# A 448-byte spacer in front of the second layer's split weights

## The edit

One array of 112 float32 elements per partition, 448 bytes, is declared and never used. All that is declared after it, the attention arrays and `w2_hi` and `w2_lo`, moves up by 448 bytes. `w2_hi` and `w2_lo` then begin 128 bytes beyond a multiple of 512 bytes; before they began 64 bytes further within the 512, at 192. `acc`, `x_hi`, `x_lo`, `raw_w`, `w1_hi`, `w1_lo`, `hid`, `h_hi` and `h_lo` stay where they were, all at 128 beyond a multiple of 512: their sizes are whole multiples of 512 bytes. No instruction is added or taken away.

```diff
         cf_sb = sb("cf_sb", [P, KC + P])
         gam, idf = cf_sb[:, 0:KC], cf_sb[:, KC:]
         zero = sb("zero", [P, KC])
+        pad_w2 = sb("pad_w2", [P, 112])
```

## The program it belongs to

```python
# q, k, v: (4 batches, 8 heads, 576 tokens, 64); heads 0-3 local mask, 4-7 strided mask
scores = where(mask, q @ k.T / 8, -1e9);  x = softmax(scores) @ v      # -> (2304, 512)
# layer 1: w_gate, w_val (512, 1536), w_out (1536, 512)
xn = x / sqrt(mean(x*x) + 1e-6) * rms_g
x = (silu(xn @ w_gate) * (xn @ w_val)) @ w_out
# layer 2: w_in (512, 2048), w_out (2048, 512)
h = x @ w_in;  r = maximum(h, 0.0);  out = (r * r) @ w_out
```

## The kernel as it stood

| what | value |
|---|---|
| median time, 3 runs | 990.41 us |
| span of the profiled execution | 991.2 us |
| TensorE matmul (PE) busy | 965.8 us, 97%, 4984 matmuls |
| TensorE weight load (PEld) busy | 808.3 us, 82%, beside the matmuls |
| VectorE (DVE) busy | 568.2 us, 57% |
| ScalarE (ACT) busy | 346.9 us, 35% |
| GpSimd (POOL) busy | 297.0 us, 30% |
| chain of waits that ended last | PE 84% |

### Its profile

How to read it: one execution, slowest core, us unless ns; L and a number is a source line. 1 busy time by engine, 2 the same in 40 slices (tenths; PEclk the granted TensorE clock), 3 DMA queues, 4 the chain that set the end, 5 groups by cost and what they waited for, 6 DMA issues and landing times.

```text
span 991.2 us, 15325 instructions
## 1 busy us (share of the span) xinstructions
PE 965.8 (97%) x4984; PEld 808.3 (82%) x4984; DVE 568.2 (57%) x1040; ACT 346.9 (35%) x642; POOL 297.0 (30%) x222
## 2 busy tenths in 40 slices
PE   7989999999999999899999999999999999999998
PEld 5868878878888888688888888888888888888886
DVE  6865557756567555768555555545454545444444
ACT  4743344434345333344222342323222222323221
POOL 2544344634436555356333341010102020202000
PEclk9999999999999999999999999999999999999999
DMA  7613323242332223222222220010101010100013
GB/s 215 194 50 104 113 66 101 100 119 83 110 116 87 78 83 96 96 74 64 64 63 63 74 86 0 1 42 1 42 0 42 0 42 0 42 0 1 0 67 124
DMA packets 35641, 67.10 MB, mean 68 GB/s; under 512 B 3984, under 2 KB 4880, under 8 KB 35600
## 3 DMA queue, kind: packets, MB, share of 16 engines
q1 hardware_dynamic: 35168, 66.17, 21.4%
q10 hardware_dynamic: 432, 0.43, 0.2%
HBM read 61.86 MB, written 4.72 MB: 67 GB/s over the span
## 4 chain that ended last, share of the span: by engine, by line
PE 84%; DVE 4%; DMA 3%; issue 3%; POOL 2%; ACT 2%; SPq 1%; DVEq 0%; ACTq 0%; POOLq 0%
PE bank L541 75%; PE bank L456 3%; PE bank L480 3%; DMA raw_w<-weights 2%; POOL w_lo L336 2%; PE bank L468 1%; DVE acc L1010 1%; ACT w_hi L773 1%; PE bank L453 1%; PE bank L491 1%; DVE hid L990 1%; DVE acc L930 1%; DMA k_sb<-kT 1%; ACT h_hi L768 0%; PE bank L510 0%
## 5 line engine op out<-in xcount | busy, mean ns | idle before, releaser
L336 POOL TENSOR_TENSOR w_lo<-raw_w,w_hi 128x512 fp32r<-128x512 f32 x176 | 234.6, 1358 | 566.7 <-ACT w_hi L773 566.7
L541 PE MATMUL bank<-x_hi,w_hi 128*128 (+2 forms) x800 | 299.7, 375 | 1.6 <-POOL x_lo L364 1.6
L541 PE MATMUL bank<-x_hi,w_lo 128*128 (+2 forms) x800 | 295.9, 370 | 0.0
L541 PE MATMUL bank<-x_lo,w_hi 128*128 (+2 forms) x800 | 295.8, 370 | 0.0
L541 PE MATMUL bank<-h_hi,w_hi 128*128 128x512 f32 (+1 forms) x560 | 209.0, 373 | 7.0 <-DVE acc L1010 4.8
L541 PE MATMUL bank<-h_lo,w_hi 128*128 128x512 f32 (+1 forms) x560 | 207.9, 371 | 0.0
L541 PE MATMUL bank<-h_hi,w_lo 128*128 128x512 f32 (+1 forms) x560 | 207.8, 371 | 0.0
L1010 DVE TENSOR_TENSOR acc<-bank,acc 128x512 f32 (+2 forms) x360 | 207.4, 628 | 0.7 <-PE bank L541 0.7
L763 ACT ACTIVATE act_sb<-bank 128x512 f32<-128x512 f32 (+1 forms) x140 | 77.2, 551 | 289.7 <-PE bank L541 289.5
L541 PEld LDWEIGHTS bank<-x_hi,w_hi 128*128 128x128 f32 x800 | 150.8, 189 | 27.2 <-issue 1.8
L541 PEld LDWEIGHTS bank<-x_hi,w_lo 128*128 128x128 f32 x800 | 150.6, 188 | 27.2
(11 more groups left out here) (52 smaller groups left out, 546.0 us busy)
## 6 DMA issues: line engine op xcount, KB each, us to landing
raw_w<-weights SPq DMA_DIRECT2D x176, 256.0 KB, 2.9
q_sb<-qT SPq DMA_DIRECT2D x16, 288.0 KB, 3.2
k_sb<-kT SPq DMA_DIRECT2D x32, 144.0 KB, 3.9
out<-acc SPq DMA_DIRECT2D x4, 1024.0 KB, 4.5
v_sb<-v_local SPq DMA_DIRECT2D x8, 390.0 KB, 4.8
v_sb<-v_strided SPq DMA_DIRECT2D x8, 325.0 KB, 4.1
out<-acc SPq DMA_DIRECT2D x2, 256.0 KB, 3.1
mask_sb<-consts_bf ACTq DMA_DIRECT2D x1, 224.0 KB, 4.2
```

Of the source, the lines that this page charges most:

```text
L336: nc.gpsimd.tensor_tensor(lo, raw_w[:, i, :], hi.bitcast(F32), ALU.subtract).then_inc(w_split[i], 1)
L541: mm = nc.tensor.matmul(ps[:, 0:width], w[:, col:col + P], x, start=(first and p == 0), stop=(last and p == 2), skip_group_check=True)
```

## A guess before measuring

The prediction took TensorE to bound the kernel in layer 2, through the distance between matmul starts. Its terms summed as 990.4 - 10.2 + 2.6 + 0.2 = 983.0 us; it forecast 983.5 us, range 979.5 to 991.5 us.

## Timing with the edit

The kernel now needs 0.75% less time.

The kernel after took 982.91 us (median of 6 runs, 981.70 to 984.55), against 989.98 us of the kernel before in 6 runs. The ratio is 0.9925, with a 95% interval of 0.9907 to 0.9942: 7.1 us less. The profiled execution went from 991.2 to 982.6 us.

A forecast was written before the change was run, and what follows sets the result against it.

The forecast's parts named there:

- Its own sum: Whole kernel: 990.4 - 10.2 + 2.6 + 0.2 = 983.0 us, all on the path that sets the end.
- The two signs: Layer 2 at layer 1's pace: a wide matmul gains 6.7 ns, a narrow one loses 6.7 ns.
- a gain of 10.2 us on the wide matmuls: Layer 2: 1536 wide matmuls each 6.7 ns cheaper at layer 1's pace, 10.2 us gained.
- a loss of 2.6 us on the narrow ones: Layer 2: 384 narrow matmuls each 6.7 ns dearer at layer 1's pace, 2.6 us lost.
- The last term: Layer 2, after narrow matmuls: six wide ones at 230 ns before the pace returns; 8 such places cost 0.2 us.
- The cause as named: Layers 1 and 2: the weights' address within 512 bytes sets matmul cost, 128 against 192, 6.7 ns per matmul.
- The strongest rival: Layer 2: something else sets the pace; wide stay 233.3 ns, narrow rise to 120 ns, 993 us; no separate chance given.

## Review

### Why the prediction was right

**The main cause.** How far apart two neighbouring matmuls start in layer 2 depends on how far its weights lie from x and h in SBUF, counted within 256 bytes. The change brought that distance from 64 bytes to 0, and a wide step (512 columns) fell from a mean of 233.3 to 227.1 ns, while a narrow one (256 columns) rose from 113.9 to 119.5 ns. Layer 2 has 1536 wide and 384 narrow ones and TensorE never waits there, so 1536 x 6.2 - 384 x 5.6 = 9.52 - 2.15 = 7.4 us come off the end. The unbroken run of 2742 matmuls at the end of the chain of waits went from 545.64 to 538.26 us, 7.38 us less, and the median went from 989.98 to 982.91 us. With layer 2's weights moved alone and all else in place, that run took 538.25 us and the kernel 983.35 us, 0.993 of the kernel before.

**Reading the cost from starts, not from durations.** The prediction took the price of a matmul from the distance between starts, found layer 1 faster for wide ones and slower for narrow ones, and gave layer 2 that pace. Layer 2 did take it, to 226.7 and 120.0 ns away from the changes of width. The durations that the profile prints, 0.39 or 0.40 us for a wide one in both kernels, overlap and could not have given the sum. The forecast of 983.5 us was 0.6 us off. Its own sum was 983.0 us, and it gave no reason for the 0.5 us more.

**The two signs.** It set a gain of 10.2 us on the wide matmuls against a loss of 2.6 us on the narrow ones and 0.2 us for slow first steps after each narrow run. The traces give 9.5 us, the slow first steps included, and 2.2 us. The last term was sized too small. It counted 8 places in layer 2 where wide matmuls follow narrow ones. The trace has 23, three for each of layer 2's 8 weight parts less one at the end. The first six wide steps take 231.3 ns there on the mean, 4.6 ns more than the later ones, so they cost 23 x 6 x 4.6 ns = 0.6 us. The narrow ones lost 0.4 us less than forecast: they grew by 5.6 ns on the mean and not by 6.7, and the first step of each narrow run even fell, from 118.0 to 113.1 ns. These two misses cancel, and that is luck. Leaving the narrow ones out would have put the forecast 2.6 us too low.

**The cause as named.** The prediction blamed the address of the weights within 512 bytes, 128 good and 192 bad. That was right for this change and wrong as a rule, twice over. It came from comparing layer 1 and layer 2, and x and h lie at 128 in both, so the comparison could not tell an address from a distance. With x, h and the weights all at 192, wide steps were 227.1 ns and the kernel took 983.84 us, so what counts is the distance and not the address. With the weights 256 bytes from x and h, the steps were again 227.1 and 119.5 ns and the time 982.91 us, so 256 bytes off is as good as 0, and a match within 512 isn't needed. With the distance at 128 wide steps were 232.5 ns, narrow ones 119.0 ns, and the kernel took 992.52 us, a ratio of 1.0022 (1.0008 to 1.0036) to the kernel before: slower than at 64.

**The other side.** The strongest rival was that order of banks and inputs set layer 2's pace, and that wide ones would stay at 233.3 ns. Nothing in that order was changed, and the pace did change.

**The attention arrays.** They hold the data of the attention stage and moved with the spacer too, and the prediction counted nothing for them. That holds as far as it can be seen: with them put back, and layer 2's weights at the new place, the kernel took 983.35 us, against 982.91 us. Four kernels that are the same as the one before up to layer 2 began their unbroken run between 434.22 and 438.17 us, so an effect of 1 or 2 us in the early part would not show in one profile each.

**What is shown and what is not.** Shown is that the distance sets the step, at the distances that were tried: 0, 64, 128, 256 and -64 bytes. x and h were never moved apart from each other. That the distance acts because the load of the next weights and the stream of x or h read the same memory at once is only argued: it fits that only their distance counts. When the low half of the weights alone lay 64 bytes off, the steps that began with a matmul by that half grew most, to 235 ns, which is one step later than expected, and the other two grew by 2 ns. The step also has a pattern that a plain meeting of one load and one stream doesn't explain. Weights 64 bytes above x and h give wide steps that alternate between 230.8 and 235.8 ns, in twos, although the products repeat in threes; 64 bytes below them the steps repeat in threes, 229.1, 231.8 and 225.9 ns. Which load and which stream meet stays open. The Trainium skill, in "TensorE: Matmul & The Clock Gate", section "Step-by-step: what each phase is for", says of TensorE's two read ports that "Loading the next tile's weights doesn't steal SBUF read bandwidth from the running matmul." The runs here don't fit a load that is free at any address: with the same instructions at clock 1.00 in layer 2, moving the weights by 64 bytes changes the wide step by 6 ns. For the addresses the measurement decides.

### What to carry to other kernels

Where TensorE never waits and reloads weights for every matmul, look at the distance between starts, by width and by array, and compare stages that do the same matmul: a difference of 3% at the same clock may be no more than where the arrays lie. For float32r products like these, put the stationary arrays at the same remainder within 256 bytes as the moving ones, which here cost 448 unused bytes, or 192 for the same steps. It pays for matmuls of 512 columns; for those of 256 columns the aligned place was the slower one, 119.5 ns against 113.9 ns at 64 bytes, so weigh the two by their numbers. Count also how often wide matmuls follow narrow ones, since slow steps come there: 4.6 ns on each of the first six in the kernel after.

### What the runs showed of the hardware

- An address can cost a wide matmul time and give it back to a narrow one: at distance 0 the step was 227.1 ns wide and 119.5 ns narrow, at 64 it was 233.3 and 113.9 ns, and a wide and a narrow one together take 347 ns in both. At 128 they take 351.5 ns, so this is no general balance.
- The sign of the distance counts. With the weights 64 bytes above x and h a wide step took 233.3 ns, with them 64 bytes below 228.9 ns.
- The pace has a memory of some steps: after a run of narrow matmuls the first six wide ones took 231.7 ns each, in the stretch shown in the trace of the kernel after, before the step of 226.7 ns came back.
- Weights of which only the low half is off cost 231.1 ns a wide step on the mean, nearer to all off (233.3 ns) than to none (227.1 ns).
